# Turning the first layer's later x tiles on VectorE and through memory instead of on TensorE

**Profile.** One profiled execution on the slowest core, in us unless ns is written; L12 is line 12 of the kernel. 1 busy time (PEld: TensorE's weight loads), 2 busy tenths in 40 slices (PEclk: granted clock), 3 DMA queues, 4 the chain that ended last, 5 costly groups with the idle time before them and its releaser, 6 DMA issues.

```text
span 619.3 us, 8458 instructions
## 1 busy us (share of the span) xinstructions
PE 598.8 (97%) x2994; PEld 506.9 (82%) x2994; DVE 293.0 (47%) x701; ACT 243.9 (39%) x537; POOL 250.3 (40%) x246
## 2 busy tenths in 40 slices
PE   7789699999999999999999999999999999999997
PEld 7788688888888888877888887878888888888886
DVE  6569558757879897661331115661131212221112
ACT  3658366656465765533544445311021101110010
POOL 7443268687676767554766666300000000000000
PEclk9889799999999999999999999999999999999999
DMA  6897534362734423233445553000000100010001
GB/s 150 162 167 150 138 86 126 92 153 69 173 87 119 120 85 103 69 95 89 141 143 147 153 149 112 12 1 1 0 1 1 68 0 0 0 68 1 0 1 68
DMA packets 103291, 51.11 MB, mean 83 GB/s; under 512 B 52436, under 2 KB 93908, under 8 KB 103252
## 3 DMA queue, kind: packets, MB, share of 16 engines
q1 hardware_dynamic: 102208, 50.34, 31.6%
q10 hardware_dynamic: 1044, 0.26, 0.2%
HBM read 47.45 MB, written 6.29 MB: 87 GB/s over the span
## 4 chain that ended last, share of the span: by engine, by line
PE 86%; DMA 3%; SPq 3%; DVE 3%; POOL 2%; issue 1%; ACT 1%; ACTq 0%; DVEq 0%; POOLq 0%
PE ps L654 26%; PE ps L656 26%; PE ps L655 26%; PE ps L752 4%; DMA stage<-in_moe_w_ch 3%; PE ps L717 2%; SPq L396 1%; SPq L397 1%; POOL w_lo_a L575 1%; PE ps L885 1%; PE ps L676 1%; DVE x L1530 0%; POOL w_hi_a L571 0%; DMA limits<-in_n_local 0%; PE ps L730 0%
## 5 line engine op out<-in xcount | busy, mean ns | idle before, releaser
L575 POOL TENSOR_TENSOR w_lo_a<-stage,w_hi_a 128x512 fp32r<-128x512 f32 x94 | 125.0, 1350 | 29.9 <-ACT w_hi_a L987 29.2
L654 PE MATMUL ps<-xT_hi,w_hi_a 128*128 128x512 f32 (+1 forms) x240 | 93.7, 391 | 2.4 <-DVE hT_lo L1401 1.7
L1513 DVE SCALAR_TENSOR_TENSOR hT_lo<-ps,hT_hi 128x512 fp32r<-128x512 f32 x36 | 24.9, 692 | 149.0 <-ACT hT_hi L1150 149.0
L656 PE MATMUL ps<-xT_hi,w_lo_a 128*128 128x512 f32 (+1 forms) x240 | 93.4, 389 | 0.0
L655 PE MATMUL ps<-xT_lo,w_hi_a 128*128 128x512 f32 (+1 forms) x240 | 93.4, 389 | 0.0
L654 PE MATMUL ps<-w_hi_a,hT_hi 128*128 128x512 f32 x232 | 92.9, 400 | 0.0
L656 PE MATMUL ps<-w_hi_a,hT_lo 128*128 128x512 f32 x232 | 90.6, 391 | 0.0
L655 PE MATMUL ps<-w_lo_a,hT_hi 128*128 128x512 f32 x232 | 90.6, 390 | 0.0
L1150 ACT ACTIVATE hT_hi<-ps 128x512 fp32r<-128x512 f32 x36 | 21.5, 598 | 170.3 <-PE ps L656 170.3
L1305 DVE STREAM_TRANSPOSE probsT<-probs 32x256 f32<-32x256 f32 (+1 forms) x212 | 70.5, 333 | 8.4 <-ACT probs L1036 5.6
L581 POOL TENSOR_TENSOR hT_lo<-h_full,hT_hi 128x512 fp32r<-128x512 f32 x29 | 38.0, 1309 | 54.8 <-ACT hT_hi L1077 54.8
(11 more groups left out here) (132 smaller groups left out, 999.8 us busy)
## 6 DMA issues: line engine op xcount, KB each, us to landing
stage<-in_moe_w_ch SPq DMA_DIRECT2D x120, 256.0 KB, 2.8
vt<-in_v SPq DMA_DIRECT2D x12, 256.0 KB, 3.7
q_blk<-q_laid SPq DMA_DIRECT2D x12, 256.0 KB, 4.2
out<-x SPq DMA_DIRECT2D x12, 256.0 KB, 2.1
q_raw<-in_q SPq DMA_DIRECT2D x6, 256.0 KB, 3.9
q_laid<-in_q SPq DMA_DIRECT2D x16, 96.0 KB
k_laid<-in_k SPq DMA_DIRECT2D x16, 96.0 KB
xc<-k_laid SPq DMA_DIRECT2D x6, 256.0 KB, 4.6
```

The costliest lines, as they stand in the source:

```text
L575: nc.gpsimd.tensor_tensor(w_lo(u), stage[:, u % 3, :], w_hi(u).bitcast(F32), ALU.subtract).then_inc(split, 1)
L654: pe.matmul(dst, a_hi, b_hi, start=first, stop=False)
L656: return pe.matmul(dst, a_lo, b_hi, start=False, stop=last)
L1513: V.scalar_tensor_tensor(hT_lo[:, f % 2, :], ps[:, H2_BANK + f % 2, :], 0.0, hT_hi[:, f % 2, :].bitcast(F32), ALU.max, ALU.subtract).then_ ...
```

**Timings so far.**

| what | before |
|---|---|
| median of 3 runs | 619.98 us (619.13 to 620.59) |
| the profiled execution's own time | 621.08 us |
| its span in the profile | 619.3 us |
| granted TensorE clock, mean | 0.989 |
| busy TensorE matmul (PE) / VectorE (DVE) / ScalarE (ACT) / GpSimd (POOL) | 598.8 / 293.0 / 243.9 / 250.3 us |
| share of TensorE in the chain that ended last | 86% |
| VectorE busy from 180 to 240 us | 52.81 of 60 us |
| the 48 TensorE transposes of centred tiles (L676) | 7.7 us busy |

**Computes.**

```python
B, H, S, D = 2, 8, 768, 64           # d_model = 512
a = softmax(q @ k.T / sqrt(D) - slope[h] * dist, over the kept keys)
x = (a @ v).transpose(0, 2, 1, 3).reshape(B, S, 512)
xn = (x - mean(x)) / sqrt(var(x) + 1e-6) * g_ln
x = x + relu(xn @ w_ch1) @ w_ch2                 # moe_w_ch1 512x2048, moe_w_ch2 2048x512
u = x + (relu(x.T @ w_tok1) @ w_tok2).T
out = u + relu(u @ w_ch1) @ w_ch2                # moe2, 512x1536 and 1536x512
```

**Modification.** For tiles 4 to 11 VectorE centres the tile in four pieces, block columns first, and transposes it in 32x32 blocks. ScalarE's queue stores it to memory (`spill_x`, one transfer); in the following round SyncE's queue brings it back in place with four transfers (`place_x`), into the next tile's part of x, or into `h_full` for the last. ScalarE copies the high half after the round's weight splits (`place_hi`), VectorE takes the low half (`place_lo`). TensorE no longer turns these tiles.

```diff
@@ xT tiles of the first layer: memory and landing place @@
+        x1_spill = nc.dram_tensor("x1_spill", (TT - CT, LANES, GLOB, LANES, P), F32, kind="Internal").ap()
...
+        def x1_landing(n):
+            return x[:, n + 1, :] if n + 1 < TT else h_full[:]
+        def x1_turned(n):
+            return x1_landing(n).rearrange("p (i a r) -> p a i r", i=LANES, a=KC)
@@ sync @@
+            def place_x(n):
+                sp.wait_ge(x1_spilled, 16 * (n - CT + 1))
+                for b in range(LANES):
+                    sp.dma_start(x1_landing(n)[b * GLOB:(b + 1) * GLOB].rearrange("p (i f) -> p i f", i=LANES),
+                                 x1_spill[n - CT, :, :, b].rearrange("i c f -> c i f")).then_inc(x1_placed, 16)
             for u in range(len(units)):
+                for n in range(CT, TT):
+                    if u == unit_at(PAIRS * (n + 1) + 2) + 1:
+                        place_x(n)
...
@@ tensor, rounds @@
-            last_extra = -1
             for r in range(1, ROUNDS + 1):
...
-                if extra_of(g)[0] and g < STEPS + PAIRS:
-                    if last_extra > 0:
-                        wait_extra(last_extra)
-                    extra(g)
-                    last_extra = g
                 outward1(r - 1, range(CT // 2))
@@ scalar @@
+            def spill_x(n):
+                act.wait_ge(one.xc_ready, n + 1)
+                act.dma_start(x1_spill[n - CT].rearrange("i c b f -> (i c) b f"),
+                              xc[:, 0, :].rearrange("p (b f) -> p b f", b=LANES)).then_inc(x1_spilled, 16)
+            def place_hi(n):
+                act.wait_ge(x1_placed, 16 * LANES * (n - CT + 1))
+                nc.scalar.copy(xt_tile(xT_hi, (n // CT) % 2, n % CT).rearrange("p a (i r) -> p a i r", r=GLOB), x1_turned(n)
                                ).then_inc(one.xT_hi_ready, 1)
...
                 relu_hi(r)
-                if r:
-                    extra(g)
+                if g % PAIRS == 1 and CT <= g // PAIRS - 1 < TT:
+                    spill_x(g // PAIRS - 1)
...
                 for _ in range(splits_in(r)):
                     split_hi(next(units))
+                if g % PAIRS == 2 and CT <= g // PAIRS - 1 < TT:
+                    place_hi(g // PAIRS - 1)
@@ vector, center_tile @@
-                    dve.wait_ge(one.xc_turned, n - 1 if n <= CT else n)
+                if 2 <= n <= CT:
+                    dve.wait_ge(one.xc_turned, n - 1)
+                elif n > CT:
+                    dve.wait_ge(x1_spilled, 16 * (n - CT))
...
+                if n < CT:
+                    V.scalar_tensor_tensor(xc_of(n), x[:, n, :], moments[:, n, 0:1], gain[:],
+                                           ALU.subtract, ALU.mult).then_inc(one.xc_ready, 1)
+                else:
+                    from_x, from_gain = (t.rearrange("p (a b c) -> p b a c", a=KC, c=GLOB) for t in (x[:, n, :], gain[:]))
+                    for b in range(LANES):
+                        c = V.scalar_tensor_tensor(xc[:, 0, b * P:(b + 1) * P].rearrange("p (a c) -> p a c", a=KC),
+                                                   from_x[:, b], moments[:, n, 0:1], from_gain[:, b],
+                                                   ALU.subtract, ALU.mult)
+                    c.then_inc(xc_centered, 1)
+                    dve.wait_ge(xc_centered, n - CT + 1)
+                    V.transpose(xc[:, 0, :], xc[:, 0, :]).then_inc(one.xc_ready, 1)
...
+            def place_lo(n):
+                dve.wait_ge(one.xT_hi_ready, n + 1)
+                rows = "p a (i r) -> p a i r"
+                V.tensor_tensor(xt_tile(xT_lo, (n // CT) % 2, n % CT).rearrange(rows, r=GLOB), x1_turned(n),
+                                xt_tile(xT_hi, (n // CT) % 2, n % CT).rearrange(rows, r=GLOB).bitcast(F32), ALU.subtract
+                                ).then_inc(one.xT_lo_ready, 1)
@@ vector, rounds @@
                     if g + 1 < STEPS:
                         add_bias(g + 1)
-                    extra(g)
                 else:
...
                         finish_tile(g // PAIRS - 1)
-                    extra(g)
+                    if g % PAIRS == 2 and CT <= g // PAIRS - 1 < TT:
+                        place_lo(g // PAIRS - 1)
                     if g + 1 < STEPS:
                         add_bias(g + 1)
```

More of the change, by code:

```diff
@@ L295, in build @@
         last_done = sem("last_done")
+        xc_centered = sem("xc_centered")
+        x1_spilled = sem("x1_spilled")
+        x1_placed = sem("x1_placed")
         stored = sem("stored")
@@ L1020, in x_hi @@
                                ).then_inc(one.xT_hi_ready, 1)
+            def spill_x(n):
[5 more added lines that the diff above has]
+                nc.scalar.copy(xt_tile(xT_hi, (n // CT) % 2, n % CT).rearrange("p a (i r) -> p a i r", r=GLOB), x1_turned(n)
+                               ).then_inc(one.xT_hi_ready, 1)
             def extra(g):
@@ L1371, in center_tile @@
                 dve.wait_ge(moments_ready, n + 1)
-                if n >= 2:
-                    dve.wait_ge(one.xc_turned, n - 1 if n <= CT else n)
+                if 2 <= n <= CT:
+                    dve.wait_ge(one.xc_turned, n - 1)
+                elif n > CT:
+                    dve.wait_ge(x1_spilled, 16 * (n - CT))
                 if n == 0:
                     dve.wait_ge(gain_loaded, 16)
-                V.scalar_tensor_tensor(xc_of(n), x[:, n, :], moments[:, n, 0:1], gain[:],
-                                       ALU.subtract, ALU.mult).then_inc(one.xc_ready, 1)
+                if n < CT:
[10 more added lines that the diff above has]
+                    V.transpose(xc[:, 0, :], xc[:, 0, :]).then_inc(one.xc_ready, 1)
                 if n % CT == CT - 1:
```

**Outcome.** New time over old: 1.0195, so slower.

| what | before | after |
|---|---|---|
| median | 620.29 us (4 runs) | 632.52 us (629.6 to 633.06, 4 runs) |
| ratio after to before | | 1.0195, 95% interval 1.0162 to 1.0229 |
| the profiled execution's own time / its span | 621.08 / 619.3 us | 632.56 / 630.8 us |
| VectorE busy | 293.0 us | 308.6 us |
| share of TensorE / VectorE in the chain that ended last | 86% / 3% | 64% / 17% |

A forecast was written before the change was run, and what follows sets the result against it. The prediction took TensorE to bound the kernel in the rounds, with any new wait paid in full. Its terms, -2.8 + 1.1 + 3.5 = +1.8 us, gave 621.8 us, range 619.2 to 623.8.

The forecast's parts named there:

- the forecast's three terms: Whole kernel: -2.8 us for removed TensorE transposes, +1.1 us for the last tile's longer wait, +3.5 us at the chunk boundary.
- The transposes cost their issue slots, 2.8 us in all.: On TensorE, four transposes cost 0.35 us of slot, not their duration; removing eight tiles' transposes gives 2.8 us.
- VectorE needs 1.1 us more a tile.: On VectorE, centring in four pieces and turning adds about one whole-tile pass (0.69 us) and three issues, 1.1 us a tile.
- For most tiles VectorE's waits absorb it.: On VectorE, for all but the last tile, the added 1.1 us a tile fits into its existing waits.
- In round 29 the wait for the hidden low half grows by 1.1 us.: Last tile's round: VectorE must still make hT_lo, so TensorE's existing 1.70 us wait for it grows by 1.1 us.
- At the start of the second and third chunk the hidden matmuls start 3.5 us late, through transfers, held weight loads and the queue behind the splits.: Chunk boundary: memory trip, issuing, three splits, both halves and queued hT_lo delay the next hidden matmuls about 3.5 us.

**Why the prediction was wrong.**

The forecast was 621.8 us, and the kernel took 632.52. The main cause: TensorE was freed of eight tiles' transposes, worth 0.41 us a tile, and VectorE got 1.95 us a tile (15.6 us in all), among rounds like those from 180 to 240 us, in which it was busy 52.81 of 60 us already. In the traces VectorE takes its instructions in the order of the program, so this time stands ahead of the turned probabilities, of the tiles' own low halves and of the hidden activations' low half, and TensorE waits for all three. With VectorE's share made as short as before (one centring pass, no turn, one input of the low half in PSUM, so that the first MLP computes on other values), and the last tile's high half taken ahead of ScalarE's weight splits, the kernel with the same memory trip took 618.25 us, 0.9966 of the old one; with the memory trip left out and VectorE's work kept, it took 631.1 us.

In the traces the changed kernel starts each round later than the old one, and this lag grows by 11.24 us from the first round to round 33. It divides so (own sums from the rounds' starts): 3.3 us gained by the missing transposes; 7.4 us lost before the last tile; 7.1 us lost at the last tile, of which 3.0 us are the lower clock. Beside the forecast's three terms, -2.8 + 1.1 + 3.5 us, the traces show -3.3 + 1.1 + 2.95, and two that it had at nothing: 7.4 us of waits before the last tile, and 3.0 us of low clock.

- *The transposes cost their issue slots, 2.8 us in all.* Right, and a little small: 0.41 us a tile was measured, 3.3 us.
- *VectorE needs 1.1 us more a tile.* Too small: the new path's own instructions add 2.3 us, and VectorE's whole balance is 1.95 us. I added one pass to the old centring. The four pieces take 1.14 us undisturbed, against 0.75 for the one pass they replace, and 1.8 on average; the turn adds 0.71, and the low half went from 0.69 to between 0.80 and 1.68 us, because both of its inputs now lie in SBUF while GpSimd works. With one input in PSUM it took 0.69 in all eight cases, and three like it in the second layer, with both inputs in SBUF and GpSimd all but idle, took 1.89 together. The Trainium skill, page "GPSIMD Engine Reference", section "Specifications", says that GpSimd shares its SBUF interfaces with VectorE and that VectorE's instructions with two SBUF inputs contend with it. The traces agree: 0.69 us without that contention and up to 1.68 with it.
- *For most tiles VectorE's waits absorb it.* This is the step that failed. It cost 7.4 us: late attention values in rounds 4 to 28 (5.2 us) and the start of the second chunk, where tile 7's low half came 2.2 us late. VectorE did wait in the old rounds, but one such wait stands before the tile's low half and ends with ScalarE, and ScalarE in turn fell behind: its exponents waited 62.2 us for VectorE's bias step instead of 34.6. So, as I read the rows, the lateness was handed round the engines instead of being absorbed. One centring pass without the turn gave 625.7 us and took 5.9 of these 7.4 us away in its trace; the low half with one input in PSUM alone gave 627.69 us and took 4.2 us away.
- *In round 29 the wait for the hidden low half grows by 1.1 us.* Right in its effect: round 30 started 1.09 us later. The wait itself grew by 0.68 us, from 1.70 to 2.38.
- *At the start of the second and third chunk the hidden matmuls start 3.5 us late, through transfers, held weight loads and the queue behind the splits.* One term stood for both. The second chunk's start is part of the 7.4 us above. At the third the size was near, 2.95 us, which was luck in part, for the reason was half wrong. Without any memory trip the start was still 2.48 us late, and with the low clock behind it 4.20 us were lost instead of 4.41. With only the order on ScalarE changed, the last tile's high half ahead of three splits, it lost 0.16 us and the kernel took 628.0 us.
- *Missing from the sum: the clock.* After the waits of 2.38 and 2.79 us TensorE's granted clock was 0.69 and 0.66 in the 5 us windows, and matmuls came every 0.43 us instead of 0.23. It cost about 1.6 and 1.46 us, a term that the prediction put at nothing. The Trainium skill, page "TensorE: Matmul & The Clock Gate", section "What's actually happening", says that the clock is gated by how busy the engine has been, with 1.2 GHz when little and 2.4 GHz when busy; the traces show these two levels, in the 0.43 and 0.23 us.

The losses don't simply add: where the clock fell in round 16, in the kernel with the last tile put back on TensorE, TensorE was later by 1.6 us and VectorE, as I read it, made up its arrears, so the next rounds lost 1.14 instead of 2.40 us. How the 7.4 us divide between centring and low half is therefore open; shortening either alone removed the whole loss at the second chunk.

**What to carry to other kernels.**

Moving work off the bounding engine paid only the issue slots it held there (0.41 us for four transposes, not their 1.1 us of durations), so the engine that takes it must have room of its own at that place in its queue, not on average: look what stands behind the new work, in order, before the bounding engine waits for it. An elementwise step that read PSUM and was moved to read two SBUF tensors took up to 2.4 times as long where GpSimd was working, so price it at that place and not by its old duration. Where a tile is needed at a boundary, put its copies ahead of work that is needed rounds later: one reordered copy gave back 4.25 us of lag (4.41 to 0.16).

**What the runs showed of the hardware.**

- The same wait may or may not lower TensorE's clock: a wait of 1.8 us at round 16 left it at 1.00 in the changed kernel and lowered it to 0.69 (windows of 3 us) with the last tile put back on TensorE. After the wait of 2.38 us six matmuls still ran at full pace before the pace halved; after 2.79 us the first was slow already. The low clock cost from nothing to about as much as the wait itself: with the low half's input in PSUM the wait before round 30 was 2.81 us, and the slow matmuls after it cost 2.8 us more.
- A 128x512 centring pass in VectorE takes 0.75 us undisturbed. A quarter of it in runs of 32 columns takes 0.34 us in the records, and four take 1.14 us: four pieces cost half as much again as one pass.
- The first 75 us, which the change doesn't touch, differed by -1.46 to 1.86 us between profiled executions of these kernels, so that medians of a few runs carry about that much scatter; starts of rounds compared in two traces told apart tenths of a microsecond.
